# First head of an attention chain: maximum jobs in other banks and in one run, second head turned behind them, queries loaded first, unread transposes added

### Which function is being tuned?

```python
def _attn_ref(q, k, v):                       # 4 batches x 8 heads, 1152 x 64, float32
    q_pool = q.reshape(B, H, S // 2, 2, D).mean(axis=3)
    scores = scale * np.matmul(q_pool, k.transpose(0, 1, 3, 2))
    scores = scores - np.max(scores, axis=-1, keepdims=True)
    attn = np.exp(scores)
    attn = attn / (np.sum(attn, axis=-1, keepdims=True) + 1e-09)
    return np.matmul(attn, v)                 # 576 x 64 for each of the 32 heads

def reference(**kwargs):
    ...
    x = attn_out.transpose(0, 2, 1, 3).reshape(B * S, H * D)
    x = _moe_ref(x=x, **moe_kwargs)           # soft mixture of 8 experts, 4 slots each
    return _moe2_ref(x=x, **moe2_kwargs)      # x @ w_in, gate, @ w_out
```

### What does the change do?

Head 0's maximum jobs use banks 2 to 5 in place of 4 to 7, and its first job waits for the rounded queries, not for the low parts. Head 1's keys are turned behind head 0's third job, its queries behind the sixth; the end pieces of both heads share one place behind the jobs on VectorE. `scores(0, 0)` goes ahead of head 1's first job. The queries' load is issued ahead of the keys'. Five groups of transposes of the identity, 35 in all, are added; nobody reads what they write.

```diff
-        def job_bank(j):
+        def job_bank(m, j):
+            if m == 0:
+                return 2 if j % 2 == 0 else 4
             return 6 if j % 2 == 0 else 4
         def tail_bank(m):
-            return 2 * (m % 2) + 1 if m < 2 else 2 * ((m + 1) % 2) + 1
+            if m < 2:
+                return 1 - m
+            return 2 * ((m + 1) % 2) + 1
         def neg_bank(m):
-            return 2 * (m % 2)
+            return 4 if m == 0 else 2 * (m % 2)
...
+            load_q(0)
             load_k(0)
-            load_q(0)
...
             def turn(m, j):
-                if m > 0:
+                if m == 1:
+                    pe.wait_ge(max_free, 1)
+                elif m > 1:
                     pe.wait_ge(max_free, JOBS * m - 1)
...
             def row_max(m, j):
+                if m == 0 and j in (0, QF):
+                    pe.wait_ge(rounded, 2 if j == 0 else ROUNDS)
                 if j == 0:
-                    pe.wait_ge(turn_free, 2 * m + 2)
+                    if m > 0:
+                        pe.wait_ge(turn_free, 2 * m + 2)
...
-                if n == 0 and s == 1:
-                    pe.wait_ge(turn_free, 4)
+                if n == 0 and s == 0:
+                    pe.wait_ge(turn_free, 3)
...
+            def warm(count, bank):
+                for _ in range(count):
+                    pe.transpose(ps[:, bank, 0:P], ident[:], ident[:])
+
+            warm(14, 0)
             turn(0, 0)
             turn(0, 1)
-            for j in range(JOBS):
-                row_max(0, j)
+            warm(5, 0)
+            row_max(0, 0)
+            row_max(0, 1)
+            warm(5, 0)
+            row_max(0, 2)
+            turn(1, 0)
+            row_max(0, 3)
+            row_max(0, 4)
+            row_max(0, 5)
+            turn(1, 1)
+            pe.wait_ge(max_free, QF + 1)
+            warm(6, 2)
             turn_neg_max(0)
-            turn(1, 0)
-            turn(1, 1)
+            warm(5, 5)
...
-                    if n + 1 < HEADS and s in JOB_STEPS:
+                    if n + 1 < HEADS and s in JOB_STEPS and (n > 0 or s > 0):
                         row_max(n + 1, JOB_STEPS.index(s))
                     scores(n, s)
+                    if n == 0 and s == 0:
+                        row_max(1, 0)
...
 # ScalarE: round_k_q is split into round_k (turned 2m + 1) and round_q (turned 2m + 2)
 # VectorE: low_k_q is split into low_k, low_q and low_ends
-            low_k_q(0)
+            low_k(0)
+            low_q(0)
             tops(0, False)
+            low_ends(0)
+            low_ends(1)
             place_neg_max(0)
             dve.wait_ge(zeroed, 1)
-            low_k_q(1)
+            low_q(1)
+            low_k(1)
```

More of the change, by code:

```diff
@@ L582, in row_max @@
                 if j == QF:
+                    b = job_bank(m, j)
                     for t in (0, 2, 1, 3):
                         g = t // 2
-                        pe.matmul(ps[:, 6 + g, P * (t % 2):P * (t % 2) + P], q_hi[m % 2][rows_of(g), P * t:P * t + P],
+                        pe.matmul(ps[:, b + g, P * (t % 2):P * (t % 2) + P], q_hi[m % 2][rows_of(g), P * t:P * t + P],
                                   k_hi[m % 2][rows_of(g), KP:KP + P], start=True, stop=True)
-                    mm = pe.matmul(ps[:, 6, 2 * P:3 * P], q_hi[m % 2][rows_of(0), P * QF:P * QT],
+                    mm = pe.matmul(ps[:, b, 2 * P:3 * P], q_hi[m % 2][rows_of(0), P * QF:P * QT],
                                    k_hi[m % 2][rows_of(0), KP:KP + P], start=True, stop=True)
@@ L591, in row_max @@
                     for g in range(2):
-                        mm = pe.matmul(ps[:, job_bank(j) + g, :], q_hi[m % 2][rows_of(g), P * t:P * t + P],
+                        mm = pe.matmul(ps[:, job_bank(m, j) + g, :], q_hi[m % 2][rows_of(g), P * t:P * t + P],
                                        k_hi[m % 2][rows_of(g), 0:KP], start=True, stop=True)
@@ L1035, in high, with round_k, round_q @@
                 nc.scalar.activation(dst, src, ACT.Copy).then_inc(rounded, 1)
-            def round_k_q(m):
+            def round_k(m):
+                act.wait_ge(turned, 2 * m + 1)
+                high(k_hi[m % 2][:, 0:KP], ps[:, 6, :])
+            def round_q(m):
                 kh, qh, b = k_hi[m % 2], q_hi[m % 2], tail_bank(m)
-                act.wait_ge(turned, 2 * m + 1)
-                high(kh[:, 0:KP], ps[:, 6, :])
                 act.wait_ge(turned, 2 * m + 2)
@@ L1050, in _ @@
             double_q(0)
-            round_k_q(0)
+            round_k(0)
+            round_q(0)
             double_q(1)
-            round_k_q(1)
+            round_k(1)
+            round_q(1)
             double_q(2)
@@ L1058, in _ @@
                 if n + 2 < HEADS:
-                    round_k_q(n + 2)
+                    round_k(n + 2)
+                    round_q(n + 2)
                 if n + 3 < HEADS:
@@ L1269, in low, with low_k, low_q, low_ends @@
                 return nc.vector.tensor_tensor(dst, src, hi.bitcast(F32), ALU.subtract)
-            def low_k_q(m):
-                kh, kl, qh, ql, b = k_hi[m % 2], k_lo[m % 2], q_hi[m % 2], q_lo[m % 2], tail_bank(m)
+            def low_k(m):
                 dve.wait_ge(rounded, ROUNDS * m + 1)
-                low(kl[:, 0:KP], ps[:, 6, :], kh[:, 0:KP]).then_inc(turn_free, 1)
+                low(k_lo[m % 2][:, 0:KP], ps[:, 6, :], k_hi[m % 2][:, 0:KP]).then_inc(turn_free, 1)
+            def low_q(m):
                 dve.wait_ge(rounded, ROUNDS * m + 2)
-                low(ql[:, 0:P * QF], ps[:, 7, :], qh[:, 0:P * QF])
+                low(q_lo[m % 2][:, 0:P * QF], ps[:, 7, :], q_hi[m % 2][:, 0:P * QF])
+            def low_ends(m):
+                b = tail_bank(m)
                 dve.wait_ge(rounded, ROUNDS * m + ROUNDS)
-                low(kl[:, KP:KP + P], ps[:, b, 0:P], kh[:, KP:KP + P])
-                low(ql[:, P * QF:SQ], ps[:, b, P:P + QLAST], qh[:, P * QF:SQ]).then_inc(turn_free, 1)
+                low(k_lo[m % 2][:, KP:KP + P], ps[:, b, 0:P], k_hi[m % 2][:, KP:KP + P])
+                low(q_lo[m % 2][:, P * QF:SQ], ps[:, b, P:P + QLAST], q_hi[m % 2][:, P * QF:SQ]).then_inc(turn_free, 1)
             def top_of_rows(m, j):
@@ L1283, in top_of_rows @@
                 if j == QF:
+                    b = job_bank(m, j)
                     nc.vector.tensor_reduce(mx[:, 0:QF * NC].rearrange("p (g i c) -> p g i c", g=2, i=2)[:, :, :, NC - 1],
-                                            ps[:, 6:8, 0:2 * P].rearrange("p g (i k) -> p g i k", i=2), AX.X, ALU.max)
-                    top = nc.vector.tensor_reduce(mx[0:QLAST, QT * NC - 1:QT * NC], ps[0:QLAST, 6, 2 * P:3 * P], AX.X, ALU.max)
+                                            ps[:, b:b + 2, 0:2 * P].rearrange("p g (i k) -> p g i k", i=2), AX.X, ALU.max)
+                    top = nc.vector.tensor_reduce(mx[0:QLAST, QT * NC - 1:QT * NC], ps[0:QLAST, b, 2 * P:3 * P], AX.X, ALU.max)
                 else:
-                    t, b = min(j, QF), job_bank(j)
+                    t, b = min(j, QF), job_bank(m, j)
                     w = q_cols(t)[1]
@@ L1358, in _ @@
                 if n + 2 < HEADS:
-                    low_k_q(n + 2)
+                    low_k(n + 2)
+                    low_q(n + 2)
+                    low_ends(n + 2)
                 if n + 1 < HEADS:
```

### What does the profiler show before the change?

One profiled execution on the slowest core, in us unless ns is written; L12 is line 12 of the kernel. 1 busy time (PEld: TensorE's weight loads), 2 busy tenths in 40 slices (PEclk: granted clock), 3 DMA queues, 4 the chain that ended last, 5 costly groups with the idle time before them and its releaser, 6 DMA issues.

```text
span 751.7 us, 16896 instructions
## 1 busy us (share of the span) xinstructions
PE 729.4 (97%) x6404; PEld 545.6 (73%) x6404; DVE 481.8 (64%) x764; ACT 395.5 (53%) x784; POOL 477.5 (64%) x399
## 2 busy tenths in 40 slices
PE   4999999999999999999999999999999999999997
PEld 2777777777777777777777766633678888888886
DVE  6777677677776776776767755622895455454542
ACT  1466465565664665655656634313765454545453
POOL 1568878878788788787887884210784444444442
PEclk9999999999999999999999999999999999999999
DMA  3232344434434434434344216899501010101011
GB/s 101 67 91 66 104 119 100 144 101 135 122 87 139 119 95 138 112 113 135 98 139 119 73 31 258 312 390 387 203 0 43 1 43 0 42 0 42 1 42 43
DMA packets 51621, 81.82 MB, mean 109 GB/s; under 512 B 14556, under 2 KB 20572, under 8 KB 51548
## 3 DMA queue, kind: packets, MB, share of 16 engines
q1 hardware_dynamic: 51468, 80.69, 35.1%
q10 hardware_dynamic: 80, 0.13, 0.0%
HBM read 75.94 MB, written 4.79 MB: 107 GB/s over the span
## 4 chain that ended last, share of the span: by engine, by line
PE 87%; POOL 5%; DVE 4%; issue 2%; ACT 1%; DMA 0%; SPq 0%; POOLq 0%; DVEq 0%; ACTq 0%
PE ps L647 17%; PE ps L624 8%; PE ps L937 8%; PE ps L935 8%; PE ps L936 8%; PE ps L592 6%; PE ps L628 5%; PE ps L626 5%; PE ps L630 5%; POOL p_sum L486 4%; PE ps L658 3%; PE ps L557 2%; PE ps L925 2%; PE ps L849 2%; PE ps L823 2%
## 5 line engine op out<-in xcount | busy, mean ns | idle before, releaser
L486 POOL TENSOR_TENSOR p_sum<-p_sum,probs 128x576 f32<-128x576 f32 x158 | 234.6, 1485 | 23.2 <-ACT probs L1021 0.9
L1290 DVE TENSOR_REDUCE mx<-ps 128x2 f32<-128x1024 f32 (+1 forms) x160 | 189.4, 1217 | 80.9 <-PE ps L592 78.7
L1021 ACT ACTIVATE probs<-ps 128x576 f32<-128x576 f32 x288 | 183.7, 651 | 40.7 <-PE ps L630 27.2
L525 POOL TENSOR_TENSOR g_lo<-g_buf,g_hi 128x384 fp32r<-128x384 f32 x96 | 102.0, 1065 | 99.2 <-ACT g_hi L1182 99.2
L647 PE MATMUL ps<-probs,v_sb 128*64 128x288 f32 x1152 | 146.8, 409 | 0.1
L647 PEld LDWEIGHTS ps<-probs,v_sb 128*64 128x64 f32 x1152 | 79.8, 137 | 56.2 <-issue 5.0
L1519 DVE SCALAR_TENSOR_TENSOR v_buf<-u_buf 128x384 f32<-128x384 f32 x96 | 61.0, 635 | 87.3 <-ACT u_buf L1175 86.3
L935 PE MATMUL ps<-wo_hi,g_hi 128*128 128x512 f32 x282 | 110.6, 392 | 1.1 <-POOL g_lo L525 1.0
L937 PE MATMUL ps<-wo_lo,g_hi 128*128 128x512 f32 x282 | 110.9, 393 | 0.0
L936 PE MATMUL ps<-wo_hi,g_lo 128*128 128x512 f32 x282 | 110.6, 392 | 0.0
L1175 ACT ACTIVATE u_buf<-ps,half 128x384 f32<-128x384 f32 x96 | 55.7, 581 | 93.3 <-PE ps L925 93.3
(11 more groups left out here) (211 smaller groups left out, 1092.2 us busy)
## 6 DMA issues: line engine op xcount, KB each, us to landing
pre<-in_moe_w SPq DMA_DIRECT2D x41, 512.0 KB, 5.1
k_raw<-in_k SPq DMA_DIRECT2D x32, 288.0 KB, 4.0
v_sb<-in_v SPq DMA_DIRECT2D x32, 288.0 KB, 3.5
q_raw<-in_q SPq DMA_DIRECT2D x32, 256.0 KB, 2.6
from_x<-in_moe_w SPq DMA_DIRECT2D x9, 512.0 KB, 5.6
p_inv<-inv_dram SPq DMA_DIRECT2D x62, 72.0 KB, 2.6
out<-o_stage SPq DMA_DIRECT2D x34, 128.0 KB, 2.3
staged<-in_moe_w SPq DMA_DIRECT2D x8, 512.0 KB, 8.5
```

The lines of the kernel that those rows point to most:

```text
L486: nc.gpsimd.tensor_tensor(total, total, probs[:, u, :], ALU.add).then_inc(probs_added, 1)
L1021: nc.scalar.activation(dst, ps[:, b0:b0 + 2, 0:HALF], ACT.Exp, scale=SCORE_SCALE).then_inc(exp_done, 1)
L1290: top = nc.vector.tensor_reduce(mx[0:w, NC * t:NC * t + 2], ps[0:w, b:b + 2, :], AX.X, ALU.max)
```

### How fast was the old version?

| what | before |
|---|---|
| median of three runs | 752.89 us |
| the profiled execution's own time | 753.44 us |
| its span | 751.7 us |
| TensorE matmul busy | 729.4 us, 97% |
| VectorE, ScalarE, GpSimd busy | 481.8, 395.5, 477.5 us |
| chain that ended last, TensorE's share | 87% |
| granted TensorE clock on the page, all 40 slices | 9 tenths or more |

### Faster or slower?

Change in run time: -0.68%.

The changed kernel takes 748.33 us, the median of four runs (746.98 to 750.26); the kernel before beside it 753.21 us. The ratio is 0.9932 (95% interval 0.9919 to 0.9946), 4.9 us saved. The profiled execution took 750.26 us, the slowest of the four, with a span of 748.6 us.

The account below looks back on a forecast made before the run. The first 22 us were taken as the bound, by TensorE's wait for subtractions and work behind the join. Order 3.3 us (2.4 plus 0.9) and rate 1.6 us sum to 4.9 us saved: 748.0 us, range 746.6 to 750.0.

Parts of the forecast that it names:

- The stretch is on the path: First 22 us: TensorE runs without gaps from there into the later stages, so head 0's gain reaches the end nearly whole.
- The first reduction 1.1 us earlier: Start of head 0: queries landing first (about 0.4 us) and end-piece subtraction leaving the front; join at about 16.5 us.
- The order worth 3.3 us: From the join to head 1's first job: job near 19.8 us, 2.4 us earlier, with 0.9 us of scores done.
- The rate worth 1.6 us: Head 0's steps: unread transposes make TensorE fast before the scores, up to 2.2 us more, 1.6 counted.
- The slower way: Head 0: rate stays low, unread transposes block needed work, reductions starve; 7 us lost against 3 gained, 756.5 us; slower 0.02.

### Why was the prediction right?

The kernel went from 753.21 to 748.33 us, and the cause is in the first 27 us, up to the start of the transposes of head 2's keys ("the turn of head 2"). Two things share the 4.9 us: work of head 1 that stood behind the maxima of head 0 was moved among them, and TensorE was kept busy with transposes that nobody reads, so that its clock was at 2.4 GHz, not 1.2, when the first steps of scores ran. With the new order alone the kernel took 750.57 us (2.8 us saved), with unread transposes alone 751.70 us (1.65 us saved).

**The stretch is on the path, and its gain is carried to the end.** Right. In the profiles the turn of head 2 started 4.49 us earlier (27.10 us for 31.59), and at the last head 4.22 us of that were left. Over all fourteen kernels that were profiled, what an execution took beyond the start of the turn of head 2 was 721.7 to 722.2 us in eleven, and about 1 us more in three.

**The first reduction 1.1 us earlier, the join at 16.5 us.** Right: the first reduction started at 9.65 us for 10.76, and the join, which gives head 0's maxima, ended at 16.52 us. The forecast put 0.4 us of it down to the queries landing first. The rounding of the queries did start 0.37 us earlier (7.85 for 8.22), but what the order of the loads is worth hangs on the rate. With the keys' load first again the kernel took 748.25 us, the same. In the profile of the changed kernel the pooling was 1.05 us earlier, but the keys' turn 0.89 us later and slow, and the queries' turn behind it started at 6.33 us for 6.24. Where the first turn of keys was fast, the first job started at 6.92 to 7.43 us in four profiles with queries first, and at 7.80 us in the one with the keys first. The rest came from the first job's wait, which the change shortened: from the end of the queries' turn to the first job it was 1.75 us in the kernel before, 1.00 us in the changed kernel, and 1.83 us with the low parts of head 0 put back ahead of it.

**The order worth 3.3 us.** Somewhat high. Head 1's first job was to start at 19.8 us, 2.4 us earlier, with 0.9 us of scores done. Measured: 20.10 us with the unread transposes, 20.41 us without them, and 0.96 us of scores done, so 3.06 and 2.75 us. The part that was mis-sized is the way from the join to `scores(0, 0)`: 1.9 us in the forecast (16.5 to 18.4), 2.59 us measured (16.52 to 19.11). What holds it is `q_neg`, which waits on VectorE for the low parts of head 1's end pieces, done at 17.88 us; `q_neg` starts at 18.03. The six unread transposes ahead of the transpose of the maxima, 1.49 us at the slow rate, add at most 0.15 us to that: without any unread transposes the way still takes 2.35 us. The largest single part of the order's gain is the turn of head 1 between the jobs: with that put back behind the maxima the kernel took 751.15 us, and `scores(0, 0)` started 1.94 us later.

**The rate worth 1.6 us.** Right in kind, a little low: leaving the unread transposes out cost 1.83 us at the turn of head 2 and 2.2 us on the medians (750.57 against 748.33). The two errors of size cancel (2.8 for 3.3 us, 2.2 for 1.6 us), and that the sum of 4.9 us fits so well is in part luck. It rests on the same four transposes that took 1.06 us at 18 us and 0.66 us at 31 us in the kernel before; there the slow rate lasted to about 27.7 us. The Trainium skill, "TensorE: Matmul & The Clock Gate", section "What's actually happening", describes this as a clock that is halved by default and released by activity. The traces agree with that: durations of 1.06 and 0.66 us for the same four transposes, and a fall to a granted 0.50 behind stretches of partial idleness.

**What the forecast left out: when the clock rises and whether it stays up differ from one execution to the next.** The forecast assumed one rise, ahead of the scores. In the profile of the changed kernel the clock rose near 11 us, during the second group of five unread transposes. It fell at 14.4 us for 3.4 us, behind idle gaps of 0.6 and 0.5 us among the jobs, and rose again at 17.9 us, only 1.2 us ahead of the first scores. It fell once more at 482 us, which cost 1.6 us of the gain there (4.23 us ahead of it, 2.66 us behind). So this execution, the slowest of the four, has a span 3.1 us shorter than before, not 4.5. In the profile of the kernel with the keys' load first there are gaps of 0.7 and 0.5 us among the jobs and no fall. Filling the gaps makes falls rarer: 20 runs of four kernels with the gaps among the jobs filled have a mean clock of 0.998 or more, where three of the changed kernel's four runs have 0.995. With 14 more unread transposes in the gaps, among the jobs and ahead of the experts, three taken away ahead of the maxima, and four more at the front to keep TensorE busy until the keys land at 5.4 us, the kernel took 746.64 us, in five runs within 0.76 us; the changed kernel's four runs lie 3.3 us apart.

**The slower way.** The forecast priced at 7 us a case in which the rate stays low, the unread transposes stand in front of needed work and the reductions starve behind head 1's keys. Each of these shows in part. Five unread transposes at the slow rate stand ahead of the first job, which starts 0.36 us behind the rounding that it waits for, and 0.05 us behind it without them or at the fast rate. Six hold the transpose of the maxima back, of which at most 0.15 us reaches `q_neg`. The reductions starved for 0.40 us behind head 1's keys in the kernel without unread transposes, and not in the changed kernel. Together that is some tenths of a us. The later 21 bring nothing that the medians show: with only the 14 at the front the kernel took 748.26 us, as fast as with all 35, though its mean clock was lower (0.990 to 0.993).

### What carries over to other kernels?

When a kernel starts with dependent small steps on three engines, look for work of the next item that can stand in the waits of the first, and price it from the chain of waits; what stands behind the last reduction is what counts. Compare the duration of one and the same instruction early and late: the granted clock in the profile can read 1.00 while TensorE runs at half its rate. Put unread work that keeps the clock up inside waits, and see what each group holds back at the slow rate and who waits for that: six transposes delayed the next needed one by 0.9 us here, and the chain by at most 0.15 us. And do not weigh small parts of a change by one profile each when the clock can rise early in one and late in the other.

### What did the runs show of the hardware?

When the clock rises is a matter of the execution, not only of the program. Eight kernels have the same 14 unread transposes, from 1.5 us to 4.8 us, and behind it the same first turn of keys at 4.9 to 5.4 us. In three profiles that turn was fast; in the other five it was slow, and the rise came between about 7 and 11 us. Nor is it only the gap of 0.5 to 0.7 us ahead of that turn: two kernels with 18 transposes and no gap rose at 7.4 us and ahead of 5.4 us. Of a kernel with the gaps among the jobs filled, which had the slow one, and of one with the first turn fast:

```profile
5.43 1.12 PE L563 MATMUL ps<-ident,k_raw 128*128 128x128 f32 x4 [0.66 <-DMA k_raw<-in_k]
```

```profile
5.28 0.66 PE L563 MATMUL ps<-ident,k_raw 128*128 128x128 f32 x4 [0.66 <-DMA k_raw<-in_k]
```

The Trainium skill says in "TensorE: Matmul & The Clock Gate", section "What's actually happening", that the point of the rise varies with when the first matmul lands, by half a microsecond either way. The traces agree that it varies, but by several us, with the first unread transpose at 1.5 us in all of them. The program with the keys' load first had an early rise and no fall in its profile, and its turn of head 2 came 2.3 us before that of the changed kernel, though their medians are the same within 0.1 us. The section "HAM oscillation — how this bites in real kernels" of that page of the Trainium skill ties the falls of its kernel to long idle waits. Here the clock fell behind gaps of at most 0.9 us, with TensorE busy for 1.19 and 1.05 of 2.00 us, so a long wait is not needed. Nor does such a gap bring a fall each time: ahead of the experts the same waits of 0.9 and 0.38 us stand in ten profiles, and the clock fell in two. That the same chance makes the spread of the changed kernel's runs (3.3 us, where the kernel before has 1.2 us) is likely, but not shown: there is one profile of each kernel.
